# TensorE without code ahead of its attention loop: nine passes, the first jumping over what does not exist

**Profile.** The page is one execution under the profiler, slowest core; times in us unless marked ns, Lnnn a source line. Parts: engine busy times, 40 slices in busy tenths (PEclk is TensorE's granted clock), DMA queues, the critical chain, the costliest instruction groups (busy, mean ns, idle before and its releaser), DMA issues.

```text
span 894.1 us, 26345 instructions
## 1 busy us (share of the span) xinstructions
PE 857.9 (96%) x10769; PEld 778.0 (87%) x10770; DVE 479.8 (54%) x883; ACT 380.8 (43%) x735; POOL 158.9 (18%) x115
## 2 busy tenths in 40 slices
PE   5789999998899999999999999999999999999997
PEld 4678888886789999999998899899899899899897
DVE  6679999999944324342442940641641641631630
ACT  4457788787434224322432830520620620520520
POOL 1000000000278444525444001001001001001001
PEclk9999999999899999999999999999999999999999
DMA  7257777773235445345455210010010010000000
GB/s 299 88 190 260 257 260 260 258 284 102 88 121 204 155 150 173 132 132 169 157 149 167 37 45 27 0 44 26 0 44 26 0 44 26 0 9 26 1 10 27
DMA packets 44002, 99.42 MB, mean 111 GB/s; under 512 B 10720, under 2 KB 30848, under 8 KB 40000
## 3 DMA queue, kind: packets, MB, share of 16 engines
q1 hardware_dynamic: 39056, 86.18, 27.9%
q0 software_dynamic: 3936, 11.60, 4.4%
q10 hardware_dynamic: 976, 1.18, 0.4%
HBM read 83.98 MB, written 14.99 MB: 111 GB/s over the span
## 4 chain that ended last, share of the span: by engine, by line
PE 76%; DVE 14%; issue 6%; DMA 1%; ACT 0%; SPq 0%; DVEq 0%; POOL 0%; ACTq 0%; POOLq 0%
PE h_banks L1421 23%; PE y_banks L1431 22%; PE y_banks L1402 13%; PE h_banks L1383 13%; DVE A L652 3%; DVE K L638 2%; DVE St L662 2%; DVE T L584 2%; DVE RK L609 1%; PE xt_ps L1357 1%; PE yt L321 1%; DMA x_rows<-xs 1%; DVE R L609 1%; PE ms L355 1%; PE sc L263 0%
## 5 line engine op out<-in xcount | busy, mean ns | idle before, releaser
L1421 PE MATMUL h_banks<-yT,W 128*128 128x512 f32 x864 | 202.6, 395 | 0.0
L1431 PE MATMUL y_banks<-W,g 128*128 128x384 f32 x1152 | 200.8, 334 | 0.0
L1431 PEld LDWEIGHTS y_banks<-W,g 128*128 128x128 f32 x1152 | 200.0, 188 | 0.6
L1421 PEld LDWEIGHTS h_banks<-yT,W 128*128 128x128 f32 x864 | 161.9, 187 | 39.1
L1500 ACT ACTIVATE relu<-h_banks 128x512 f32<-128x512 f32 x96 | 57.6, 599 | 237.6 <-PE h_banks L1421 237.6
L1402 PE MATMUL y_banks<-h,W 128*128 128x448 f32 x576 | 120.9, 368 | 0.0
L1383 PE MATMUL h_banks<-xT,W 128*128 128x448 f32 x576 | 118.7, 366 | 1.4 <-ACT xT L1451 1.1
L1383 PEld LDWEIGHTS h_banks<-xT,W 128*128 128x128 f32 x576 | 107.9, 188 | 10.7 <-issue 2.2
L1402 PEld LDWEIGHTS y_banks<-h,W 128*128 128x128 f32 x576 | 107.0, 188 | 8.6
L1577 DVE TENSOR_TENSOR relu<-relu 128x512 f32<-128x512 f32 x96 | 66.5, 692 | 70.8 <-ACT g L1504 70.1
L1595 DVE COPY stage<-y_banks 128x384 f32<-128x384 f32 x24 | 13.4, 558 | 164.9 <-PE y_banks L1431 164.9
(11 more groups left out here) (174 smaller groups left out, 967.7 us busy)
## 6 DMA issues: line engine op xcount, KB each, us to landing
stage<-in_w SPq DMA_DIRECT2D x15, 1536.0 KB
V<-in_vs SPq DMA_DIRECT2D x16, 1296.0 KB, 8.0
RK<-in_rkw SPq DMA_DIRECT2D x15, 1160.0 KB, 5.4
y_columns<-y_sb SPq DMA_DIRECT2D x8, 672.0 KB, 3.6
x_rows<-xs SPq DMA_DIRECT2D x32, 144.0 KB, 6.9
yb<-y_columns SPq DMA_DIRECT2D x5, 768.0 KB
stage<-in_w_in SPq DMA_DIRECT2D x2, 1536.0 KB
stage<-in_w_out SPq DMA_DIRECT2D x2, 1536.0 KB
```

The lines of the kernel that those rows point to most:

```text
L1421: ins = pe.matmul(h_ps[f % BANKS][:], w_in_of[wp][:, f // NF1, k, f % NF1 * P:(f % NF1 + 1) * P], yT[yp][:, k, :], start=(k == 0 and i == ...
L1431: ins = pe.matmul(y_ps[s % 2][:, 0:X], g[gp][:, f, s * P:(s + 1) * P], w_out_of[wp][:, f, :], start=(f == 0 and i == 0), stop=(f == NF2 - ...
```

**Timings so far.**

| | before |
|---|---|
| median of 3 runs | 897.89 us |
| profiled execution, span | 894.1 us |
| TensorE busy | 857.9 us (96%) |
| VectorE busy | 479.8 us (54%) |
| ScalarE busy | 380.8 us (43%) |
| GpSimd busy | 158.9 us (18%) |

**Computes.**

```python
B, H, S, D = 4, 8, 768, 48
for t in range(S):
    kt, vt, rt, wt = k[:, :, t], v[:, :, t], r[:, :, t], w[:, :, t]
    cur = np.einsum('bhd,bhe->bhde', u[None] * kt, vt)
    y[:, :, t] = np.einsum('bhd,bhde->bhe', rt, state + cur)
    state = wt[:, :, :, None] * state + np.einsum('bhd,bhe->bhde', kt, vt)
# experts, with x (3072, 384) from y:  e = argmax(x @ w_gate)
#   out = softmax(x @ w_gate)[e] * sigmoid(x @ w_output_gate)[e] * (relu(x @ w1[e]) @ w2[e])
# dense:  relu(x @ w_in) ** 2 @ w_out, with w_in 384 x 2048, w_out 2048 x 384
```

**Modification.** TensorE's nine groups of scores ahead of the loop are gone. The loop runs nine passes, with a counter m of which m - 1 is the old one. In the pass m = 0, comparisons with m jump over the parts of pairs that do not exist. The three waits ahead of the loop now stand in front of the outputs of an even pair. A semaphore starts one higher so that the first pass can wait on it too. VectorE swaps two operations ahead of its own loop, since TensorE's order of the first scores changed a little: the second pair's first scores now come after the first pair's third instead of after its second. ScalarE keeps its code.

```diff
             if l == 0:
                 pe.wait_ge(ur_ready[p.s], p.twos + 1)
-                if before is not None:
-                    pe.wait_ge(sc_copied[p.s][1], before.twos + 1)
+                pe.wait_ge(sc_copied[p.s][1], before.twos + 1 + LEAD)
...
-        def body(n, o):
-            x, y, z, zz = (pair(n, o - d) for d in range(4))
+        def body(m, o):
+
+            x, y, z, zz = (pair(m - 1, o - d) for d in range(4))
+
+            def z_low():
+                if z.s == 0:
+                    pe.wait_ge(turns_loaded, 48)
+                    pe.wait_ge(v_loaded[0], 32)
+                    pe.wait_ge(cleared, 2)
+                turn_k(z, zz)
+                within(z, 0)
+                within(z, 1)
+                chunk_states(z)
+
+            def z_high():
+                for l in range(2, LEVELS):
+                    within(z, l)
+
             scores(x, 0, z)
-            scores(y, 3)
-            turn_k(z, zz)
-            within(z, 0)
-            within(z, 1)
-            chunk_states(z)
-            scores(y, 4)
-            for l in range(2, LEVELS):
-                within(z, l)
+            if o == 2:
+                with pe.If(m > 0):
+                    scores(y, 3)
+                    z_low()
+                    scores(y, 4)
+                    z_high()
+            else:
+                scores(y, 3)
+                with pe.If(m > 0):
+                    z_low()
+                scores(y, 4)
+                with pe.If(m > 0):
+                    z_high()
             scores(x, 1)
-            from_states(z)
-            scores(y, 5)
+            with pe.If(m > 0):
+                from_states(z)
+                if o == 2:
+                    scores(y, 5)
+            if o == 3:
+                scores(y, 5)
             scores(x, 2)
-            turn_y(z)
+            with pe.If(m > 0):
+                turn_y(z)
 
         for s in range(2):
...
+            pe.sem_inc(sc_copied[s][1], LEAD)
...
-        a, b = pair(0, 0), pair(0, 1)
-        scores(a, 0)
-        scores(a, 1)
-        scores(b, 0)
-        scores(a, 2)
-        scores(a, 3)
-        scores(a, 4)
-        scores(b, 1)
-        scores(a, 5)
-        scores(b, 2)
-        pe.wait_ge(turns_loaded, 48)
-        pe.wait_ge(v_loaded[0], 32)
-        pe.wait_ge(cleared, 2)
-
         pe.addr_align(256, 255)
-        half_steps(pe, body)
+        with pe.Fori(0, N_PAIRS // 2 + 1) as m:
+            for o in range(2, 4):
+                body(m, o)
...
         mask_scores(a, 2)
+        scale_k(a, 3)
         scale_r(b, 0)
-        scale_k(a, 3)
         scale_k(b, 0)
```

**Effect.** New time over old: 1.0105, so slower.

| | before | after |
|---|---|---|
| median | 897.89 us (9 runs) | 906.74 us (9 runs) |
| ratio to before, 95% interval | | 1.0105 (1.0081 to 1.0128) |
| profiled execution, span | 894.1 us | 909.8 us |
| TensorE busy | 857.9 us | 860.5 us |
| VectorE busy | 479.8 us | 480.5 us |

The forecast was 892 us, with a range of 886 to 898.5 us. The two profiled executions lie 15.7 us apart and the medians 8.85 us: the profiled execution of the changed kernel is the slowest of its nine (911.6 us), that of the kernel before lies near its fastest. So the profiles show where time went, and the medians how much it was.

A forecast was written before the change was run, and what follows sets the result against it. The prediction took TensorE to bound attention's first 64 us and VectorE to set the pace afterwards. It summed 897.9 - 5.4 (code arrival) - 2 (slower speed) + 1.6 (tests) to about 892 us, range 886 to 898.5 us.

The forecast's parts named there:

- What bounds the stretch: Attention's first 64 us: the others wait for TensorE; from there on attention runs at VectorE's pace, so earlier loss stays.
- The code is brought in once, in the first pass, so 8.4 us fall away: Loop's first pass: four waits ending with "issue", 8.4 us together, vanish because pass m = 0 brings in all code.
- 3 us of the arrival don't hide: Pass m = 0: TensorE's idle time for VectorE hides part of the code's arrival; 3 us remain, leaving 5.4 us gain.
- TensorE's slower speed costs less, 2 us: Loop's first groups, after the 3.41 us gap: less time at TensorE's slower speed, gaining perhaps 2 us.
- The tests cost 1.6 us: Eight full passes on TensorE: seven tests each, little hidden, 0.2 us a pass, 1.6 us lost.
- The way named to the slower side: Eight full passes: body no longer stays resident, code waits add some 25 us, about 920 us; slower given 0.13.

**Why the prediction was wrong.**

The main cause of the 8.85 us: TensorE now meets the loop's code in a pass with too little work to cover its arrival, its jumps outrun that arrival, and the next pass has to fetch the code once more. The same score matmuls of the first two pairs took 17.6 us in straight code and take 28.8 us in the pass m = 0 (7.00 to 35.77 us). Waits for code of 4.69, 4.04, 3.09, 2.43 and 1.39 us, 15.6 us in all, and 2.5 us for VectorE stand where the kernel before waited 7.2 us in all, 5.45 us of it for VectorE. Of the 1.39 us at the loop's branch back some 0.7 us are no arrival: so much was waited there too in a kernel whose next pass fetched nothing. With the straight code put back and all the tests kept, so that nothing is ever jumped, the kernel took 896.04 us against 898.84 us of the kernel before (95% interval of the ratio 0.9958 to 1.0003).

- **What bounds the stretch: right.** The forecast took TensorE for what the others wait for early in attention, and VectorE for what sets the pace later. TensorE's waits that end with "issue" (nothing that the profile shows released it; here, code that had not arrived) do hold up the others early on, and in the later passes of the changed kernel VectorE is busy 142.1 of 143.8 us. The 11.4 us lost by the end of m = 0 were still lost at attention's end, 11.8 us. That the medians lie only 8.85 us apart is no gain made later: the profiled execution is the slowest of the changed kernel's nine, and how the 8.85 us divide was not measured.
- **"The code is brought in once, in the first pass, so 8.4 us fall away": the step that failed.** The first full pass still waits 9.3 us for code, against 8.4 us before, and the run moves 26 packets of instructions against 21. Nearly all of it was brought in during m = 0, as forecast (six packets, where the first full pass of the kernel before moved seven), but it did not stay. A jump to code that had not arrived is what does it: in two kernels with a shorter loop body and stops in m = 0, with every jump kept short and given time the next pass moved no packet and its waits that end with "issue" came to 0.9 us; with one of these jumps made far, into code that had not arrived, m = 0 moved seven packets as well, the next pass fetched seven again and waited 6.4 us. Each of the two kernels was run once, and why the code has to come again was not shown.
- **"3 us of the arrival don't hide": this term failed by as much.** The pass m = 0 is 11.2 us longer than the straight code was, so 8.2 us more than the term. It took idle time for VectorE in the straight code as cover (2.10 and 1.42 us were its examples, 5.45 us is all of it), against four full arrivals of 2.4 to 4.7 us each.
- **"TensorE's slower speed costs less, 2 us": no gain.** The pass m = 1 opens with the same 1.56 us for the 24 first matmuls as the first pass before, against 0.92 us later, and the first full passes take 34.3 and 34.8 us. The mean granted clock of that pass was 0.92 against 0.90 before, both near the higher of its two levels, 2.4 GHz. The clock column shows 1.00 for the stretches ahead of it, where 24 matmuls took 1.56 us too, so there it does not show the slower speed; the durations do.
- **"The tests cost 1.6 us": nothing that could be measured.** No row stood behind the 0.2 us a pass. With all the tests and no jump, the time was the same or up to 0.4% lower, and the passes behind the first, up to the last pair's first scores, took 142.3 us with the tests and without.
- **The way named to the slower side was a different one.** The forecast feared that the body would no longer stay in place in any pass. It does stay, at 1,798 instructions, once m = 1 has fetched it: later passes have no waits for code. But the margin is thin. With stops added in m = 0, which made the body some 57 instructions longer, every pass fetched its code, 84 packets in all, and passes took 37.9 us instead of 22.1 us; with 96 instructions taken out again the code stayed. The forecast gave the slower side a chance of 0.13 while it priced only that one way; two misses at jumps, and a second fetch, were in none of its terms.

The Trainium skill, "Runtime: NRT & Kernel Launch", section "Instruction fetch mechanics", says that TensorE's instruction memory is a FIFO of 128 KiB, filled in blocks of 16 KiB or 256 instructions. The packets here agree, 0.43 MB in 26, about 16.5 KB each. By the blocks' size 128 KiB would be 2,048 instructions; here bodies of 1,798 stayed and bodies of about 1,855 were fetched in every pass, so the room for a loop was smaller than that here. The same section says that a taken branch to a target outside "the current 2-page window" waits for a fetch. Jumps over 48 instructions (2.10 us of idle time, as without one) and over 560 (4.66 us, ended by issue) agree with the wait. The loop's own branch back over 1,798 instructions does not: it goes without a wait from the second full pass on, so here TensorE could go back over more than two blocks without a fetch.

**What to carry to other kernels.**

Code costs time when it is first met, and what covers it is the work between one block of it (a packet, some 256 instructions) and the next: a first pass that jumps over most of a long body has little of it, and straight code for the start can be the cheaper one although it is more code. Look at the packets of the instruction queue and at waits that end with "issue" before trusting that a pass leaves its code behind; one jump to code that has not arrived was enough here to undo that. A loop body close to the limit should be counted in instructions after every change.

**What the runs showed of the hardware.**

- A taken jump on TensorE over 48 instructions added nothing to a wait of 2.10 us for VectorE; over 560 instructions the wait there was 4.66 us and over 1,072 it was 4.87 us.
- After one jump to code that had not arrived, the loop's next pass fetched seven blocks again: 26 packets instead of 19 over the run. Code that had arrived after the jump was among them; the code at the loop's start, it seems, was not.
- Loop bodies of 1,759, 1,789 and 1,798 instructions stayed in place between passes, and bodies of about 1,855 did not.
- Some 50 instructions more ahead of an aligned loop came with 17.1 us instead of 1.76 us before its first matmul. For 16 us of it no code was fetched. Filling up to a multiple of 256 instructions is the likely reason, not a shown one.
